# Reordered w_out splits on POOL, early matmuls on TensorE and one exponential moved in an attention-plus-two-MLP kernel

## What was changed

TensorE runs eight 128x128 matmuls of the identity into a PSUM bank as soon as the identity is there. In step 1 the exponential of batch 0's second bank goes ahead of two copies of x on ScalarE. POOL's split of w_out parts 0 and 1 is divided: the rounding goes ahead of a normalisation and the subtraction right behind it, ahead of `unstage`; part 3 goes between the last two normalisations. The loads of w_out parts 1 and 2 and of the w_a/w_b chunks are issued in another order.

```diff
@@ sync queue
-                if i in (3, 5):
-                    load_wo((i - 3) // 2)
+                if i in (3, 4):
+                    load_wo(i - 3)
+                if i == B - 1:
+                    load_wo(2)
+                    load_wab(2)
                 if 1 < i < B:
                     store_at(i - 2)
-                if i in (7, 8):
-                    load_wab(i - 5)
-
-            load_wo(2)
+
             load_wo(3)
-            load_wab(4)
-            load_wab(5)
+            for c in range(3, NCH):
+                load_wab(c)
             store_at(B - 2)
             load_wo(4)
             store_at(B - 1)
@@ POOL
+            def round_wo(k):
+                pool.wait_ge(wo_loaded[k % 2], 16 * (k // 2 + 1))
+                pool.tensor_copy(wo1[:, 2 * k:2 * k + 2, 0, :],
+                                 stage[:, k % 2, :].rearrange("p (f n) -> p f n", f=2)).then_inc(wo_high, 1)
+
+            def wo_remainder(k):
+                pool.wait_ge(wo_high, k + 1)
+                fs = slice(2 * k, 2 * k + 2)
+                pool.tensor_tensor(wo1[:, fs, 1, :], stage[:, k % 2, :].rearrange("p (f n) -> p f n", f=2),
+                                   plain(wo1[:, fs, 0, :]), ALU.subtract).then_inc(wo_ready, 1)
+
             def split_wo(k):
...
+                round_wo(k)
+                wo_remainder(k)
 
             for i in range(3):
                 unstage(i)
             for i in range(1, B - 1):
+
+                if i > 4:
+                    round_wo(i - 5)
                 normalise(i - 1)
+                if i > 4:
+                    wo_remainder(i - 5)
                 if i + 2 < B:
                     unstage(i + 2)
-                if i > 4:
-                    split_wo(i - 5)
 
             pool.wait_ge(wab_loaded[0], 32)
             pool.wait_ge(sread_mm, 2 * (B - 1))
             pool.tensor_copy(wch[0][:, :, :, :], wab[:, 0, :, :, 0:P]).then_inc(wc_high, 1)
             split_wo(2)
-            for i in range(B - 2, B):
-                normalise(i)
-            for k in range(3, F1 // 2):
+            normalise(B - 2)
+            split_wo(3)
+            normalise(B - 1)
+            for k in range(4, F1 // 2):
                 split_wo(k)
@@ TensorE (WARM = 8)
             pe.wait_ge(ident_ready, 1)
+            for k in range(WARM):
+
+                pe.matmul(sr_ps[:, 0:P], ident[:, :], ident[:, :], start=True, stop=True)
             for i in range(B + 1):
@@ ScalarE
             for i in range(B):
                 copy_x(i, 0)
                 copy_x(i, 1)
-                if i < 2:
-                    copy_state(i)
-                if i > 0:
+                if i == 0:
+                    copy_state(0)
+                else:
                     exp_states(i - 1, 0)
+                if i == 1:
+                    copy_state(1)
+                    exp_states(0, 1)
                 copy_x(i, 2)
                 copy_x(i, 3)
-                if i > 0:
+                if i > 1:
                     exp_states(i - 1, 1)
```

More of the change, by code:

```diff
@@ L49, in build @@
     THIRD = 1.0 / 3.0
+    WARM = 8
     assert H * D == DM and 2 * D == P and 4 * NS == P and S == BLK and B == 8 and KC == 4
@@ L390, in normalise @@
                                    ALU.mult).then_inc(a1_ready, 1)
-            def split_wo(k):
[L393 to L398, removed]
+            def round_wo(k):
[7 more added lines that the diff above has]
+                                   plain(wo1[:, fs, 0, :]), ALU.subtract).then_inc(wo_ready, 1)
+            def split_wo(k):
+                round_wo(k)
+                wo_remainder(k)
             for i in range(3):
```

## The program it belongs to

```python
# x [8, 8, 512, 64], state [8, 8, 32, 64]; per batch and head:
a  = softmax(x @ state.T / sqrt(64));  xread = a @ state
a2 = softmax(state @ x.T / sqrt(64));  sread = a2 @ x
x  = concat([xread, sread], axis=2)            # -> 4352 tokens x 512
y  = ((x @ w_a) * (x @ w_b)) @ w_out           # d_ff 1536
h  = y @ w_in;  out = (h - tanh(h)) @ w_out2   # d_ff 2048
```

## Baseline

| | before |
|---|---|
| median of 3 runs | 1457.88 us (1457.59 to 1458.42) |
| profiled execution, time | 1459.13 us |
| its span | 1457.3 us |
| TensorE (PE) busy | 1434.8 us (98%) |
| VectorE (DVE) busy | 775.7 us (53%) |
| ScalarE (ACT) busy | 593.4 us (41%) |
| POOL busy | 93.3 us (6%) |
| mean granted TensorE clock | 0.999 |

### Profiler output for the unedited kernel

One profiled execution on the slowest core, in us unless ns is written; L12 is line 12 of the kernel. 1 busy time (PEld: TensorE's weight loads), 2 busy tenths in 40 slices (PEclk: granted clock), 3 DMA queues, 4 the chain that ended last, 5 costly groups with the idle time before them and its releaser, 6 DMA issues.

```text
span 1457.3 us, 20358 instructions
## 1 busy us (share of the span) xinstructions
PE 1434.8 (98%) x7840; PEld 1158.9 (80%) x7840; DVE 775.7 (53%) x1257; ACT 593.4 (41%) x1115; POOL 93.3 (6%) x79
## 2 busy tenths in 40 slices
PE   7899999999999999999999999999999999999998
PEld 5689777777777777777788888888888888888887
DVE  4874343434343433333666656566665656656565
ACT  7843232323233333333444444444444444444443
POOL 4632000001020000023000000000000000000000
PEclk9999999999999999999999999999999999999999
DMA  8542010102020202011211001010010101001000
GB/s 246 193 155 75 1 44 1 44 1 73 1 72 1 73 0 73 0 59 58 71 46 58 1 1 58 0 58 0 0 58 0 58 0 58 0 0 44 0 29 15
DMA packets 36865, 62.77 MB, mean 43 GB/s; under 512 B 4288, under 2 KB 27840, under 8 KB 33728
## 3 DMA queue, kind: packets, MB, share of 16 engines
q1 hardware_dynamic: 35520, 61.35, 12.5%
q10 hardware_dynamic: 1280, 0.52, 0.2%
HBM read 39.85 MB, written 22.02 MB: 42 GB/s over the span
## 4 chain that ended last, share of the span: by engine, by line
PE 91%; DVE 3%; issue 3%; ACT 1%; DMA 1%; POOL 1%; SPq 0%; DVEq 0%; POOLq 0%; ACTq 0%
PE bank L25 30%; PE bank L26 29%; PE bank L27 29%; PE bank L528 3%; DMA x_stage<-in_x_dram 1%; POOL x_sb L383 1%; DVE wcl L987 0%; DVE neg L1062 0%; DVE sum L934 0%; DVE g L1064 0%; DVE neg L1054 0%; ACT wch L799 0%; DVE abl L1004 0%; DVE ab L1002 0%; DVE max L914 0%
## 5 line engine op out<-in xcount | busy, mean ns | idle before, releaser
L859 ACT CAST gh<-g 128x512 fp32r<-128x512 f32 (+1 forms) x144 | 86.0, 597 | 310.8 <-DVE g L1064 310.8
L1002 DVE TENSOR_TENSOR ab<-ab,bank 128x512 f32<-128x512 f32 (+1 forms) x108 | 70.9, 657 | 249.1 <-PE bank L27 231.8
L1054 DVE SCALAR_TENSOR_TENSOR neg<-third,h 128x512 f32<-128x512 f32 (+1 forms) x144 | 95.4, 663 | 150.7 <-ACT third L864 150.6
L25 PE MATMUL bank<-abh,wo 128*128 128x512 f32 (+1 forms) x432 | 165.8, 384 | 0.5 <-DVE abl L1004 0.4
L26 PE MATMUL bank<-abl,wo 128*128 128x512 f32 (+1 forms) x432 | 163.2, 378 | 0.0
L27 PE MATMUL bank<-abh,wo 128*128 128x512 f32 (+1 forms) x432 | 162.9, 377 | 0.0
L25 PE MATMUL bank<-ath,swh 128*128 128x512 f32 x384 | 149.4, 389 | 0.0
L26 PE MATMUL bank<-atl,swh 128*128 128x512 f32 x384 | 149.4, 389 | 0.0
L27 PE MATMUL bank<-ath,swl 128*128 128x512 f32 x384 | 149.4, 389 | 0.0
L1048 DVE TENSOR_TENSOR gl<-g,gh 128x512 fp32r<-128x512 f32 (+1 forms) x144 | 95.4, 662 | 91.3 <-ACT gh L859 91.3
L812 ACT COPY ab<-bank 128x512 f32<-128x512 f32 (+1 forms) x108 | 61.0, 564 | 203.7 <-PE bank L27 182.1
(11 more groups left out here) (115 smaller groups left out, 2932.6 us busy)
## 6 DMA issues: line engine op xcount, KB each, us to landing
x_stage<-in_x_dram SPq DMA_DIRECT2D x32, 256.0 KB, 4.7
x_d<-y SPq DMA_DIRECT2D x8, 1024.0 KB, 5.0
x_raw<-x_d SPq DMA_DIRECT2D x8, 1024.0 KB, 6.3
out_dram<-y SPq DMA_DIRECT2D x8, 1024.0 KB, 4.6
at_d<-at SPq DMA_DIRECT2D x8, 512.0 KB, 4.1
at_raw<-at_d SPq DMA_DIRECT2D x8, 512.0 KB, 5.7
stage<-in_moe_w_in_dram SPq DMA_DIRECT2D x16, 256.0 KB, 4.3
stage<-in_moe_w_out_dram SPq DMA_DIRECT2D x16, 256.0 KB, 4.2
```

Of the source, the lines that this page charges most:

```text
L25: pe.matmul(out, w_hi, m_hi, start=first, stop=False)
L859: act.copy(gh[(f - 1) % 3][:, 0:n], g[(f - 1) % 2][:, 0:n]).then_inc(g_high, 1)
L1002: dve.tensor_tensor(ab[:, 0:n], ab[:, 0:n], hidden_bank(idx, f, 1)[:, 0:n], ALU.mult).then_inc(ab_done, 1)
L1054: dve.scalar_tensor_tensor(out=neg[s][:, 0:n], in0=third[s][:, 0:n], scalar=1.0, in1=h[s][:, 0:n], op0=ALU.subtract, op1=ALU.mult).then_in ...
```

## Forecast, written ahead of the run

TensorE bounds the kernel from about 133 us, chained waits the first 105 us, where the change acts. Terms: 1.75 - 0.3 + 1.3 - 0.3 + 1.0 + 0.5 = about 4 us gained, giving 1453.8 us, range 1451.3 to 1455.8.

## Timing with the edit

The edit hardly moved the run time (-0.19%).

| | before | changed |
|---|---|---|
| median, 22 executions each | 1458.28 us (1456.35 to 1460.52) | 1455.46 us (1454.86 to 1456.95) |
| ratio, 95% interval | | 0.9981 (0.9974 to 0.9987) |
| profiled execution: time, span | 1459.13, 1457.3 us | 1456.95, 1455.2 us |

The changed kernel is 2.8 us faster by the medians and 2.1 us by the spans. The profiled execution of the changed kernel is the longest of its 22; a second profile of it, shown with the experiments, starts differently. The kernel before was profiled once.

A forecast was written before the change was run, and what follows sets the result against it.

The forecast's parts named there:

- start: At the start: eight early matmuls end TensorE's slow phase before 11 us, 1.0 us; earlier exponential on ScalarE, 0.5 us.
- part 2: Around 82 us: POOL's w_out subtraction holds VectorE's w_remainder (2.97 us for 1.23); moving it gains 1.75 us.
- the loss feared near 70 us: Near 70 us, the subtraction's new place: it meets the first w_remainder; up to 0.5 us may come back, counted as -0.3.
- the eps adds: Subtractions at 58.97 and 64.83 us lengthen VectorE's L937 and L921; moving them gains 0.5 + 0.85 = 1.3 us.
- part 3: Between the last two normalisations: subtraction holds L937 near 100 us for 1.2 us, frees L987 at 102.70; about -0.3 net.

## Looking back

### Why the prediction was right in sign and range, and wrong in where the time came from

The forecast was 1453.8 us, about 4 us gained, range 1451.3 to 1455.8. Measured were 1455.46 us and 2.8 us gained (ratio 0.9981, interval 0.9974 to 0.9987). "Faster" by more than 0.2% had the best chance, 0.74; the gain, 0.19%, fell just short of it, into "within 0.2%", which had 0.22.

In what follows, step 0 is the first of the attention steps and the first sum VectorE's sum of its token probabilities; an eps add is VectorE's small addition of a constant to such sums. Block 0 is the first token block of the first MLP. In it a w_remainder is VectorE's subtraction that splits a part of w_a and w_b, `ab` its product for one part, and `abl` the rounding remainder of that product. The parts 2 and 3 are parts of w_out, which POOL rounds with a cast and then subtracts.

**Main cause.** An earlier start alone gives as much as the whole change: with the eight early matmuls and the moved exponential, and POOL's program and the loads as before, the kernel took 1455.85 us, ratio 0.9981 (0.9971 to 0.9990), the ratio of the whole change. Taken out of the whole change, the early matmuls cost 1.9 us (1457.37 against 1455.46, measured on two chips; four of eleven executions lost nothing) and the moved exponential 0.56 us (1455.85 against 1455.29, ranges overlapping; 0.5 to 0.7 us in the profiles).

The POOL side adds, beside the new start, nothing that shows: from the first sum of step 0 to the last product of block 0 the whole change takes 108.2 us and the start alone 108.15. That is not because its terms are nothing, but because they cancel. Against the start alone the time up to block 0 is 0.56 us shorter and block 0 is 0.61 us longer: there moving part 2 of w_out away gives 0.7 us and part 3 in its new place costs 1.3. Without the early matmuls the same stretch takes 108.14 us, against 109.20 in the kernel before, so there the POOL side does give 1.06 us. What it is worth depends on the start.

By the profiles the sum comes out as follows, with the second profile of the changed kernel (3.8 us shorter than that of the kernel before): start 2.7 us where 1.5 were forecast, part 2 1.75 as forecast, the loss feared near 70 us 0 for 0.3, the eps adds 0.6 for 1.3, part 3 -1.3 for -0.3. The total is near the forecast because the errors cancel, which was luck. In the first profile (2.1 us shorter) the start gave 1.0, the rest the same. The medians' 2.8 us lie between the two.

**"The early matmuls and the exponential give 1.5 us."** Right mechanism, too small. In the kernel before TensorE ran at about half its pace up to 14.5 us: 16 score matmuls in 1.96 us against 1.09 later, eight transposes in 1.97 against 1.04, four in 1.06 against 0.66. The granted clock reads 1.00, the 2.4 GHz level, in both stretches, so that column did not show it. With the early matmuls the pace doubled between 5 and 7.5 us in five of six profiles (four transposes took 0.62 us at 5.12 us in one of them, 0.66 us at 7.67 in another), and only at about 11 us in the sixth (eight transposes in 1.89 us at 9.13, the scores in 1.09 at 11.79), where POOL copied the second piece of x 1.5 us later than in the second profile of that kernel and TensorE stood idle 1.19 us. That one was the profile taken first, which gave only 1.0 us for the start; a second profile of the same kernel gave 1.72 us more. The Trainium skill, "TensorE: Matmul & The Clock Gate", section "Part 1: The HAM clock gate", says that the array begins at half rate until it has been kept busy, and that the point of change varies from run to run of one kernel. The durations here agree with both; the granted clock in the profile does not show the half rate. The forecast had two groups, the scores and eight transposes, 0.9 us each, and from them 1 to 2.5 us "if eight matmuls ahead end the slow phase before 11 us"; it then took 1.0 for doubt. In the second profile of the changed kernel the first sum is 2.7 us earlier, which leaves about 2 us for the early matmuls: within that bracket, and twice what went into the sum. The 0.5 us for the exponential was about right. Why the pace turned late in the sixth profile is not shown; that TensorE had stood idle just before is all that the trace gives.

**"The subtraction of w_out part 2 holds a w_remainder of VectorE, and 1.75 us are on the path."** Right in size. One reading was wrong: the w_remainder (82.05, 2.97 us) does not end with POOL's subtraction (81.55, 2.39 us). That ends at 83.94 us and the w_remainder at 85.02, 1.08 us later: it waits, and then does nearly the whole of its own 1.23 us of work. With part 2 gone from there the w_remainder took 1.23 us in place of 2.97, and the lead grew from 1.56 to 3.31 us, 1.75. With the old load order put back, part 2 fell into block 0 again and the block took 1.4 us more. The 0.3 us feared near 70 us, in the subtraction's new place, did not come: whichever instruction was held there (the eps add by 2.2 us, in another profile the first w_remainder by 2.0), the time from the first sum to block 0 stayed at 57.3 to 57.4 us, and it is 57.37 with the old load order, where nothing is subtracted there.

**"Part 3 between the last two normalisations costs 0.3 us net."** This is the step that failed: it costs 1.3. One held instruction was counted, the eps add (1.2 us), and almost all of it was given back by freeing a later w_remainder. POOL's rounding cast and its subtraction held one each: the cast a w_remainder, 2.05 us for 1.21, and the subtraction the eps add, 1.12 for 0.18. The later w_remainder was freed as forecast (1.21 us for 2.05). The lead fell from 3.29 to 1.51 us and only 0.5 came back. With part 3 alone put back behind the last normalisation the kernel took 1453.70 us (1453.56 to 1454.27), ratio 0.9963, and block 0 49.54 us in place of 50.84. The waiting was moved within a stretch that VectorE bounds, not taken out of it.

**"The eps adds of steps 6 and 7 give 1.3 us."** Too large: the time from the first sum to block 0 fell from 57.93 to 57.36 us, 0.57, and it is 57.92 with POOL's old order. In step 6 the add went only from 0.65 to 0.52 us, since POOL's rounding cast (59.19 to 60.24) now holds it to 60.28; the cast had not been counted as something that holds. In step 7 the add went from 1.38 to 0.27 us, but VectorE then stood idle 0.56 us for ScalarE's copy of the scores, so less than half of the 1.11 us arrived.

**What was not foreseen.** The load order and the POOL order were taken as causes of fixed size, but their cost depends on which engine comes first. With the start alone changed, the same subtraction of part 2 began 0.16 us behind a w_remainder; POOL waited (3.31 us for 2.4) and VectorE lost 1.3 us on a short instruction in place of 1.74 us on the w_remainder, of which 0.7 against 1.75 reached the chain. So the earlier start took 1.0 us of what the new POOL order was to gain. The Trainium skill, "SBUF — State Buffer", section "Who interferes with whom", states such a rule: a VectorE instruction with two SBUF inputs, or in a two-port mode, and a POOL instruction that reads SBUF exclude each other, the first to issue wins and the other is blocked until it is done; a reduction, or an instruction with at most one SBUF input outside those modes, stays free. The trace agrees: the two-input w_remainder and `abl` and the eps adds end only after POOL's instruction (an eps add 0.04 us after it, `abl` 0.29, the w_remainder 1.08), while sums (1.21 to 1.22 us) and the products that read PSUM (0.36 to 0.42 us) keep their length beside it.

Open: how much of the remaining spread of the start (first sum at 18.22 to 19.01 us in five profiles with early matmuls) is x's landing and how much the moment at which TensorE speeds up. The kernel before has one profile, of an execution 0.85 us above its median, and its executions spread over 4 to 5.5 us (1455.59 to 1461.06 on one chip), so how often its start is as slow as in that profile is not known. x also landed latest in it: POOL's first copy of x started at 4.64 us, against 3.84 to 4.29 us in the seven other profiles, so a few tenths of the 2.7 us may be x and not the edit. The POOL order with the whole old start was not run.

### What to carry to other kernels

Before moving an instruction out of another engine's way, list what the other engine does in the new place and for the whole length of the moved pair, casts included; a hold that is moved within a stretch which the held engine bounds can cost as much as before, or more, as part 3 did. Terms of such a sum are not additive: an earlier start alone can shift two engines past each other. And where the first microseconds count, take more than one profile of both kernels, and compare durations of the same instructions, not the clock column.

### What the runs showed of the hardware

- TensorE runs at about half pace at the start with the granted clock shown as 1.00: 1.96 against 1.09 us for the same 16 matmuls. Eight matmuls of the identity during the wait for x moved the change of pace from about 14.5 us to between 5 and 7.5 us in five profiles, and to about 11 us in one.
- POOL's cast from fp32 to fp32r holds VectorE's short SBUF adds as its subtraction does: the add at 59.76 us ended at 60.28, the cast at 60.24.
- The exclusion works both ways: POOL's subtraction took 3.31 us where VectorE had started first, 2.35 to 2.4 where POOL had. VectorE's w_remainder, held from the start of its 2.97 us, still ran 1.08 us after POOL's end.
- One hold stands in the kernel before and in the changed one alike: POOL's multiplication for a late normalisation (92.14 us, 1.92 us long) holds `abl` at 92.81 to 1.53 us, for 0.43 when it runs alone.
